# Moving the wait for a head's lower parts from the transposes to its hash, in a fused attention and MLP kernel

## The chip, the cores and the metric

The kernel runs on one core of a Trainium2 chip. Five engines work side by side, each through its own list of instructions: PE (TensorE, matrix products), DVE (VectorE), ACT (ScalarE), POOL (GpSimd) and SP (SyncE, which only issues DMA transfers here). They are held together by semaphores: an instruction adds one when it is done, another waits until the count has reached a number. The metric is the time of one execution on the device, in microseconds (us), lower is better. Before the change three runs took 626.68, 625.34 and 626.88 us, median 626.68.

## What is computed

Attention in which a query sees only the keys of its own hash bucket, and then two MLPs. The attention part, which the change concerns, is for 2 batches, 8 heads, 768 tokens and head size 64:

```python
q_bits = (np.einsum('bhsd,dk->bhsk', q, proj) > 0)     # 6 bits for each token
k_bits = (np.einsum('bhsd,dk->bhsk', k, proj) > 0)
mask = q_bucket[:, :, :, None] == k_bucket[:, :, None, :]
scores = np.where(mask, scale * q @ k.T, -1e9)
attn = softmax(scores)                                 # over the keys
x = attn @ v
```

The 1536 rows of x (512 wide) go through an MLP of width 2048 (h times tanh of softplus of h) and one of width 1024 (softmax-linear unit with a layer norm). All results are float32.

## The kernel before

**Precision.** PE multiplies in a rounded format. Each float32 operand is therefore split into an upper part (its rounded value, `hi`) and a lower part (what is left, `lo`), and a product is made of two or three matmuls.

**Order of the heads.** There are 16 heads, i = 0 to 15. On PE, ACT and DVE two heads make one pass of `attention_loop`: t = 0 and t = 7 are written out, t = 1 to 6 are a hardware loop. POOL and SP have all heads written out. A head has six query tiles of 128 rows, taken in three groups of two, p = 0, 1, 2. The number jj counts tiles within a pass.

**PE in a group** (`body`, L1067 to L1099): the scores of the two tiles of the next group (8 matmuls of 384 columns, `scores`), the wait for the exponentials, 12 transposes of the probabilities of this group (`transposes`, L1003), and the products of the previous group's probabilities with v (`pv`, L1023: 12 matmuls of 256 columns, six key blocks with an upper and a lower matmul each). In group p = 1 PE also computes the hash of head i + 2 (`bit_sums`, L946: 4 matmuls of 384 columns). It does so between the two halves of `pv`; in head 0, behind both halves. The scores of group p = 2 belong already to head i + 1.

**What the hash needs.** The scaled q and k of head i + 2, split into `qk_hi` and `qk_lo`. From head 1 on POOL makes them in `split_qk` (L586 to L607), and counts the lower parts in `s_lo`. In the kernel before, PE waits for `s_lo` of head i + 2 ahead of the transposes of group p = 1 of head i. The hash goes into the PSUM bank that group 0 of the transposes also uses; ACT takes its lower half out (`lower_sums`, L719), DVE compares (`bit`) and, in group p = 2, makes the mark rows (`mark`). The transposes of p = 2 wait until `bit` has read that bank. ACT and DVE run in list order: behind `lower_sums` on ACT stand an exponential and the copy of the products, behind `bit` on DVE a row maximum.

**POOL in a head** (`body` of the gpsimd block): `split_qk(i + 2)`, three instructions; `split_v(i + 1)`, two; `early_split` (weights, even heads) or `split_x` (odd heads), two; `add_pv(i - 1)`, L624, which waits for a transfer named `moved`; in even heads `scale_x`; then the next head.

**SP in a head**: `spread_inverse`; in odd heads the load of a weight block, `w_raw`, 512 KB; `load_v(i + 3)` (L453, waits until POOL has made `split_v(i + 1)`); `move_pv(i - 1)`, the transfer `moved` (L508) for which POOL waits; six transfers that place q and k of head i + 2; `load_qk(i + 4)`; and `place_marks(i + 2)` (L482, waits for DVE's marks), four small transfers. SP issues them strictly in this order.

**The start.** Head 0 is prepared without POOL's `split_qk`. DVE makes two of its mark blocks (L893, counted in `s_mk0`), and `first_scores` on PE waits for both ahead of the second pass of the first two tiles' scores. Meanwhile POOL has copied two parts of head 0 and goes on, as soon as ACT has made its third part, with `split_qk(1)`, `split_v(0)` and then the heads.

Of the kernel before, what the change touches and what calls it, by code (L numbers as in the profile page):

```python
# [35 lines left out]
NHEAD = BATCH * HEADS  # L36
NPAIR = NHEAD // 2
QT = SEQ // P
# [38 lines left out]
def build(nc, qk_t, v, proj, w1, w2, g_ln, ident, factors, inv_rows, out):  # L77
    with ExitStack() as top:
# [256 lines left out]
        with nc.Block() as block:  # L335
# [227 lines left out]
            def _(pool):  # L563
# [109 lines left out]
                pool.wait_ge(s_first, 2)  # L673
                pool.wait_ge(s_first_a, 3)
                split_qk(1, 1, 0)
                split_v(0, 0, 0)
# [249 lines left out]
            def _(pe):  # L926
# [95 lines left out]

                def pv(t, jj, half):  # L1023

# [3 lines left out]
                    if not exists(g, NQ // 2):  # L1028
                        return
                    if half == 0:  # L1030
                        upto(s_pe, pe, g)
                        if isinstance(g, int) and g == 0:

                            pe.wait_ge(s_bit, 2)
                        for k in range(3):
                            pe.wait_ge(s_pl[k], g + 1)
                        pe.wait_ge(s_vl, i + 1)
                    for kt in range(3 * half, 3 * half + 3):
                        w = v_hl[:, s, kt].rearrange("p a d -> p (a d)")
                        for part_ in (pt_hi, pt_lo):  # L1040
# [4 lines left out]
                                                    start=first, stop=fin)  # L1045
                    if half == 1:
                        last.then_inc(s_pv, 1)
# [18 lines left out]
                def body(t):  # L1066
                    for h in range(2):  # L1067
                        for p in range(GROUPS):
# [14 lines left out]
                            if isinstance(i, int) and i == NHEAD - 1 and ahead:  # L1083

                                pe.wait_ge(s_max, NQ)
                                up(pe, 0)
                            if p == 1 and exists(i + 2, NHEAD):

                                if first_head:
                                    pe.wait_ge(c_both, 3)  # L1090
                                pe.wait_ge(s_lo, i + 3)
                            transposes(t, jj, i + 3 if p == 2 else 0)
                            pv(t, jj - 2, 0)
                            if first_head and p == 1:
                                pv(t, jj - 2, 1)
                            if p == 1:
                                for half in range(2):
                                    bit_sums(i + 2, h, half, pair_of(t, jj))
                            if not (first_head and p == 1):  # L1099
                                pv(t, jj - 2, 1)  # L1100
                attention_loop(pe, body)
                up(pe, 1)
                for half in range(2):
                    pv(NPAIR - 1, 2 * QT - 2, half)
                up(pe, 2)
# [438 lines left out]
```

## Time and profile before

| quantity | value |
|---|---|
| median of three runs | 626.68 us (625.34 to 626.88) |
| the profiled execution | 626.08 us, span 623.9 us |
| mean granted TensorE clock | 0.999 of full speed |
| PE busy | 614.5 us, 98% of the span |
| DVE, ACT, POOL busy | 448.1 us, 395.8 us, 206.7 us |
| heads on PE | to about 222 us of the span |

The span runs from the first instruction to the last one; the execution's own time holds 2.2 us more around it. The busy times of the engines overlap each other. PE is the engine to watch: where it works without a pause, a change of another engine moves nothing, and where it pauses, all that comes later on it is late by the pause. All times in the rows below are counted from the start of the span.

### The profile page before, as it was taken

The page shows a single profiled execution, that of the slowest core. Times are in us where ns is not written, and L with a number is a line of the kernel's source. Part 1 is how long each engine was busy: PE and PEld are TensorE (multiplying, and loading weights), DVE is VectorE, ACT ScalarE, POOL GpSimd, SP SyncE. Part 2 cuts the span into 40 slices and gives each one's busy share as a digit, 9 for nine tenths or more (in the row PEclk, how much of TensorE's full clock was granted, in tenths as well). Part 3 has the DMA queues.
Part 4 walks back from the last instruction along what each step waited for, and adds up shares of the span by engine and source line. Part 5 has one row for each costly group of instructions (what it writes and reads, how often), then busy time and mean ns, then how long its engine had stood idle before and what let it go on. Part 6 is the DMA issues. An engine that isn't in the chain of part 4 may idle for free.

```text
span 623.9 us, 10322 instructions
## 1 busy us (share of the span) xinstructions
PE 614.5 (98%) x3361; PEld 536.2 (86%) x3361; DVE 448.1 (72%) x845; ACT 395.8 (63%) x734; POOL 206.7 (33%) x189
## 2 busy tenths in 40 slices
PE   8999999999999999999999999999999999999998
PEld 6999999999999987888888888888888888888886
DVE  6889898989888968976565555676666676756562
ACT  8988888989888866664454444565555355545452
POOL 8458779798777520000000000000000032323330
PEclk9999999999999999999999999999999999999999
DMA  7577878767776322320000000021110023232421
GB/s 205 153 186 186 200 181 207 175 156 185 199 191 159 82 74 79 102 85 18 0 1 0 1 1 1 17 51 50 52 52 17 1 67 101 55 99 52 81 71 51
DMA packets 48548, 56.83 MB, mean 91 GB/s; under 512 B 29896, under 2 KB 33152, under 8 KB 48512
## 3 DMA queue, kind: packets, MB, share of 16 engines
q1 hardware_dynamic: 48224, 56.32, 35.4%
q8 instruction: 19, 0.31, 0.2%
q14 instruction: 17, 0.14, 0.1%
q10 hardware_dynamic: 288, 0.06, 0.1%
HBM read 25.29 MB, written 3.19 MB: 46 GB/s over the span
## 4 chain that ended last, share of the span: by engine, by line
PE 84%; POOL 4%; DMA 3%; issue 3%; SPq 3%; DVE 2%; ACT 1%; DVEq 0%; POOLq 0%; ACTq 0%
PE out L1467 11%; PE h L393 10%; PE acc L1274 7%; PE acc L1276 7%; PE acc L1275 7%; PE h L374 7%; PE h L376 7%; PE h L375 7%; PE probs_t L1017 7%; PE pv_out L1043 6%; PE scores L985 6%; DMA moved<-pv_sb 3%; SPq L482 2%; POOL qk_lo L607 1%; DVE held L865 1%
## 5 line engine op out<-in xcount | busy, mean ns | idle before, releaser
L871 DVE TENSOR_TENSOR pt_lo<-probs_t,pt_hi 128x512 fp32r<-128x512 f32 x144 | 94.2, 681 | 26.6 <-ACT pt_hi L733 26.6
L1319 POOL TENSOR_TENSOR st<-st 128x1 f32<-128x1 f32 x12 | 10.0, 833 | 283.4 <-DVE st L1414 283.4
L1151 ACT ACTIVATE u_sb<-h 128x512 f32<-128x512 f32 x48 | 28.7, 598 | 112.6 <-PE h L376 112.6
L733 ACT ACTIVATE pt_hi<-probs_t 128x512 fp32r<-128x512 f32 x144 | 80.3, 595 | 27.2 <-PE probs_t L1017 27.2
L865 DVE TENSOR_SCALAR_CACHE_REDUCE held<-scores 128x768 f32<-128x768 f32 x96 | 90.6, 945 | 1.6 <-PE scores L985 1.6
L714 ACT ACTIVATE probs<-held,nmax 128x768 f32<-128x768 f32 x96 | 89.9, 937 | 1.4 <-DVE held L865 1.0
L1043 PE MATMUL pv_out<-pt_hi,v_hl 128*128 128x256 f32 x288 | 75.4, 297 | 0.1
L1017 PE MATMUL probs_t<-id_sb,probs 128*128 128x128 f32 x576 | 71.4, 273 | 4.0 <-POOL qk_lo L607 3.5
L1017 PEld LDWEIGHTS probs_t<-id_sb,probs 128*128 128x128 f32 x576 | 64.8, 140 | 8.8 <-issue 6.9
L1043 PE MATMUL pv_out<-pt_lo,v_hl 128*128 128x256 f32 x288 | 71.4, 282 | 0.0
L1229 DVE TENSOR_SCALAR u_sb<-u_sb 128x512 f32<-128x512 f32 x48 | 20.5, 427 | 66.6 <-ACT u_sb L1151 66.6
L985 PE MATMUL scores<-k_hl,q_hh 128*128 128x384 f32 x192 | 64.3, 338 | 0.3 <-DVE held L865 0.3
L985 PE MATMUL scores<-k_hm,q_lm 128*128 128x384 f32 x192 | 64.0, 336 | 0.4 <-DVE q_lm L893 0.4
L1043 PEld LDWEIGHTS pv_out<-pt_lo,v_hl 128*128 128x128 f32 x288 | 55.1, 191 | 0.0
L1043 PEld LDWEIGHTS pv_out<-pt_hi,v_hl 128*128 128x128 f32 x288 | 54.7, 190 | 0.3 <-ACT pv_sb L742 0.3
L1467 PE MATMUL out<-w_late,yt_hi 128*128 128x512 f32 x192 | 47.6, 390 | 0.1
L1234 DVE TENSOR_TENSOR g_lo<-g_sb,g_hi 128x512 fp32r<-128x512 f32 x48 | 33.2, 692 | 19.2 <-ACT g_hi L1168 17.3
L1467 PEld LDWEIGHTS out<-w_late,yt_hi 128*128 128x128 f32 x192 | 35.9, 188 | 7.9 <-issue 0.5
L1274 PE MATMUL acc<-g_hi,w_late 128*128 128x512 f32 x108 | 42.1, 390 | 0.0
L1275 PE MATMUL acc<-g_lo,w_late 128*128 128x512 f32 x108 | 42.0, 389 | 0.0
L1276 PE MATMUL acc<-g_hi,w_late 128*128 128x512 f32 x108 | 42.0, 389 | 0.0
L374 PE MATMUL h<-x_hi,w_late 128*128 128x512 f32 x108 | 42.0, 389 | 0.0
(145 smaller groups left out, 1499.9 us busy)
## 6 DMA issues: line engine op xcount, KB each, us to landing
w_raw<-in_w SPq DMA_DIRECT2D x16, 512.0 KB, 4.5
qk_raw<-in_qk_t SPq DMA_DIRECT2D x15, 384.0 KB, 4.7
q_hh<-qk_hi SPq DMA_DIRECT2D x30, 192.0 KB, 4.5
w_raw<-in_w SPq DMA_DIRECT2D x16, 256.0 KB, 2.6
v_raw<-in_v SPq DMA_DIRECT2D x16, 192.0 KB, 3.8
moved<-pv_sb SPq DMA_DIRECT2D x16, 192.0 KB, 4.3
inv_all<-inv_rows SPq DMA_DIRECT2D x16, 192.0 KB, 4.5
out<-osb SPq DMA_DIRECT2D x12, 256.0 KB, 2.0
```

Source lines behind the costliest of these rows:

```text
L374: nc.tensor.matmul(o, w[0], xs(x_hi, c, kt), start=(kt == 0), stop=False)
L714: nc.scalar.activation(probs[:, jj % 2].rearrange("p (a n) -> p a n", a=2), held[:, jj % 2].rearrange("p (a n) -> p a n", a=2), ACT.Exp, b ...
L733: nc.scalar.activation(blocks(pt_hi, jj, g), bankful(g), ACT.Copy).then_inc(s_ph[g], 1)
L865: nc.vector.tensor_scalar(held[:, j % 2].rearrange("p (a n) -> p a n", a=2), ps[j % 2][:, :, 0:HALF], FLOOR, None, ALU.min, ALU.min, accum ...
L871: nc.vector.tensor_tensor(blocks(pt_lo, jj, g), bankful(g), blocks(pt_hi, jj, g), ALU.subtract).then_inc(s_pl[g], 1)
L985: return nc.tensor.matmul(ps[j % 2][:, half, 0:HALF], q[:, s, qs], k[:, s, cols], start=not lower, stop=bool(lower))
L1017: last = nc.tensor.transpose(ptr[g][:, at, :], probs[:, odd, P * kt:P * kt + P], id_sb[:])
L1043: last = nc.tensor.matmul(po[:, :], w, part_[:, gg, kt].rearrange("p c q -> p (c q)"), start=first, stop=fin)
L1274: nc.tensor.matmul(o, w[0], g_hi[:, m % 2], start=(f == 0), stop=False)
L1275: nc.tensor.matmul(o, w[0], g_lo[:, m % 2], start=False, stop=False)
L1276: last = nc.tensor.matmul(o, w[1], g_hi[:, m % 2], start=False, stop=(f == NF - 1))
L1467: last = nc.tensor.matmul(po2[t % 2][:, :], part_[:, f, :], wpart(NF2 + f, hi, 0), start=(f == 0 and part_ is yt_hi and hi), stop=(f == NF ...
```

## The change

Three edits, all in the attention part.

1. On PE the wait for `s_lo` (and in head 0 for `c_both`) is moved from in front of the transposes of group p = 1 to in front of the hash of that group.
2. `pv` is cut in thirds (two key blocks, 4 matmuls) instead of halves (three key blocks, 6 matmuls). In group p = 1 two thirds now stand ahead of the hash and one behind it; in head 0 all three stand ahead. In the other groups the thirds follow each other as the halves did. The matmuls and their order within `pv` are the same.
3. On POOL a wait for `s_mk0` (both mark blocks of DVE in the start) is added in front of `split_qk(1)`.

```diff
--- before.py
+++ after.py
@@ -672,6 +672,8 @@
                 nc.gpsimd.tensor_copy(q_lm[0:DH, 0, 0:HALF], qk_lo[0:DH, 0, 0:HALF]).then_inc(s_first, 1)
                 pool.wait_ge(s_first, 2)
                 pool.wait_ge(s_first_a, 3)
+
+                pool.wait_ge(s_mk0, 2)
                 split_qk(1, 1, 0)
                 split_v(0, 0, 0)
 
@@ -1020,14 +1022,14 @@
                         elif (odd, kt) == (0, 5):
                             last.then_inc(s_te, 1)
 
-                def pv(t, jj, half):
+                def pv(t, jj, third):
 
                     if jj < 0:
                         t, jj = t - 1, jj + 2 * QT
                     g, i, s, gg = pair_of(t, jj), 2 * t + jj // QT, jj // QT, (jj // 2) % 2
                     if not exists(g, NQ // 2):
                         return
-                    if half == 0:
+                    if third == 0:
                         upto(s_pe, pe, g)
                         if isinstance(g, int) and g == 0:
 
@@ -1035,7 +1037,7 @@
                         for k in range(3):
                             pe.wait_ge(s_pl[k], g + 1)
                         pe.wait_ge(s_vl, i + 1)
-                    for kt in range(3 * half, 3 * half + 3):
+                    for kt in range(2 * third, 2 * third + 2):
                         w = v_hl[:, s, kt].rearrange("p a d -> p (a d)")
                         for part_ in (pt_hi, pt_lo):
                             first = kt == 0 and part_ is pt_hi
@@ -1043,7 +1045,7 @@
                             last = nc.tensor.matmul(po[:, :], w,
                                                     part_[:, gg, kt].rearrange("p c q -> p (c q)"),
                                                     start=first, stop=fin)
-                    if half == 1:
+                    if third == 2:
                         last.then_inc(s_pv, 1)
 
                 def keep_warm(count):
@@ -1084,24 +1086,29 @@
 
                                 pe.wait_ge(s_max, NQ)
                                 up(pe, 0)
-                            if p == 1 and exists(i + 2, NHEAD):
-
-                                if first_head:
-                                    pe.wait_ge(c_both, 3)
-                                pe.wait_ge(s_lo, i + 3)
                             transposes(t, jj, i + 3 if p == 2 else 0)
                             pv(t, jj - 2, 0)
                             if first_head and p == 1:
                                 pv(t, jj - 2, 1)
+                                pv(t, jj - 2, 2)
+                            elif p == 1:
+                                pv(t, jj - 2, 1)
                             if p == 1:
+
+                                if first_head:
+                                    pe.wait_ge(c_both, 3)
+                                if exists(i + 2, NHEAD):
+                                    pe.wait_ge(s_lo, i + 3)
                                 for half in range(2):
                                     bit_sums(i + 2, h, half, pair_of(t, jj))
+                            else:
+                                pv(t, jj - 2, 1)
                             if not (first_head and p == 1):
-                                pv(t, jj - 2, 1)
+                                pv(t, jj - 2, 2)
                 attention_loop(pe, body)
                 up(pe, 1)
-                for half in range(2):
-                    pv(NPAIR - 1, 2 * QT - 2, half)
+                for third in range(3):
+                    pv(NPAIR - 1, 2 * QT - 2, third)
                 up(pe, 2)
```

How the instructions of PE stand, first at the transposes of group p = 1 in the loop, before the change (`qk_lo_ready` is the semaphore `s_lo`, `act_exp` tells of exponentials, `dve_probs_lo` that a bank of transposes has been read):

```order
L985 MATMUL scores<-k_hm,q_lm 128x384
L1091 ISA
L69 REGISTER_ALU [waits act_exp,qk_lo_ready]
L1017 MATMUL probs_t<-id_sb,probs 128x128 [waits dve_probs_lo0]
L1017 MATMUL probs_t<-id_sb,probs 128x128 x3
```

and after it:

```order
L987 MATMUL scores<-k_hm,q_lm 128x384
L69 REGISTER_ALU [waits act_exp]
L1019 MATMUL probs_t<-id_sb,probs 128x128 [waits dve_probs_lo0]
L1019 MATMUL probs_t<-id_sb,probs 128x128 x3
L1019 MATMUL probs_t<-id_sb,probs 128x128 [waits dve_probs_lo1]
```

The wait for `qk_lo_ready` is gone from the register instruction in front of the transposes; the line numbers are two higher because of the added lines.

The same group further on, from the second product matmul to the last matmul of the hash, before (`p_both` and `p_up` are the hash matrices):

```order
L1043 MATMUL pv_out<-pt_lo,v_hl 128x256
L1043 MATMUL pv_out<-pt_hi,v_hl 128x256
L1043 MATMUL pv_out<-pt_lo,v_hl 128x256
L1043 MATMUL pv_out<-pt_hi,v_hl 128x256
L1043 MATMUL pv_out<-pt_lo,v_hl 128x256
L951 REGISTER_ALU
L954 MATMUL probs_t<-qk_hi,p_both 128x384 [waits dve_probs_lo0]
L955 MATMUL probs_t<-qk_lo,p_up 128x384
L954 MATMUL probs_t<-qk_hi,p_both 128x384
L955 MATMUL probs_t<-qk_lo,p_up 128x384
```

and after:

```order
L1045 MATMUL pv_out<-pt_lo,v_hl 128x256
L1045 MATMUL pv_out<-pt_hi,v_hl 128x256
L1045 MATMUL pv_out<-pt_lo,v_hl 128x256
L1045 MATMUL pv_out<-pt_hi,v_hl 128x256
L1045 MATMUL pv_out<-pt_lo,v_hl 128x256
L1045 MATMUL pv_out<-pt_hi,v_hl 128x256
L1045 MATMUL pv_out<-pt_lo,v_hl 128x256
L1101 REGISTER_ALU
L953 REGISTER_ALU [waits qk_lo_ready]
L956 MATMUL probs_t<-qk_hi,p_both 128x384 [waits dve_probs_lo0]
L957 MATMUL probs_t<-qk_lo,p_up 128x384
```

Eight product matmuls stand ahead of the hash now instead of six, and the hash has the wait for `qk_lo_ready` in front of it.

POOL in the start, the last two copies for head 0 and the split of head 1, as a difference:

```order
 L670 COPY k_hm<-qk_hi 64x768 [waits qk_hi_ready,first_qk_hi_half,proj_both_ready]
 L672 COPY q_lm<-qk_lo 64x384 [waits first_qk_lo_half]
-L602 TENSOR_SCALAR qk_raw<-qk_raw,signs_sb 128x768 [waits qk_loaded_1,act_first_parts,pool_first_parts]
+L602 TENSOR_SCALAR qk_raw<-qk_raw,signs_sb 128x768 [waits dve_first_marks,qk_loaded_1,act_first_parts,pool_first_parts]
 L605 CAST qk_hi<-qk_raw 128x768 [waits pool_qk_scaled]
```

The order on POOL is the same; its first `split_qk` has one more semaphore to wait for.

## Rows read from the trace of the kernel before

**Rows 1.** The page: busy us, share of the span and instructions of each engine.

```profile
PE 614.5 (98%) x3361; PEld 536.2 (86%) x3361; DVE 448.1 (72%) x845; ACT 395.8 (63%) x734; POOL 206.7 (33%) x189
```

**Rows 2.** Who waited for whom, all engines: us in total, times, longest.

```profile
POOL x_f L624 <- DMA moved<-pv_sb: 35.2, 13, 7.6
...
PE probs_t L1017 <- POOL qk_lo L607: 3.5, 6, 0.7
```

**Rows 3.** PE in order of time: start, duration, what [idle before <- releaser].

```profile
8.33 0.41 PE L985 MATMUL scores<-k_hm,q_lm 128*128 128x384 f32 x1 [0.40 <-DVE q_lm L893]
...
15.40 0.34 PE L985 MATMUL scores<-k_hm,q_lm 128*128 128x384 f32 x1
16.19 1.50 PE L1017 MATMUL probs_t<-id_sb,probs 128*128 128x128 f32 x12 [0.45 <-issue]
...
29.67 1.47 PE L1017 MATMUL probs_t<-id_sb,probs 128*128 128x128 f32 x12
...
98.24 1.53 PE L1017 MATMUL probs_t<-id_sb,probs 128*128 128x128 f32 x12 [0.57 <-POOL qk_lo L607]
...
100.31 0.43 PE L954 MATMUL probs_t<-qk_hi,p_both 128*128 128x384 f32 x1
...
111.33 0.34 PE L985 MATMUL scores<-k_hm,q_lm 128*128 128x384 f32 x1
...
111.51 1.53 PE L1017 MATMUL probs_t<-id_sb,probs 128*128 128x128 f32 x12
...
193.66 0.54 PE L1017 MATMUL probs_t<-id_sb,probs 128*128 128x128 f32 x3 [0.71 <-POOL qk_lo L607]
```

**Rows 4.** DVE and POOL in the start, in order of time.

```profile
6.78 0.47 DVE L893 TENSOR_SCALAR k_hm<-bits,factors_sb 12x384 fp32r<-12x384 f32 x1
7.01 1.01 POOL L602 TENSOR_SCALAR qk_raw<-qk_raw,signs_sb 128x768 f32<-128x768 f32 x1 [0.23 <-ACT k_hl L772]
7.28 0.95 DVE L893 TENSOR_SCALAR q_lm<-bits,factors_sb 12x384 fp32r<-12x384 f32 x1
...
14.24 1.85 POOL L607 TENSOR_TENSOR qk_lo<-qk_raw,qk_hi 128x768 fp32r<-128x768 f32 x1
...
14.85 1.28 DVE L871 TENSOR_TENSOR pt_lo<-probs_t,pt_hi 128x512 fp32r<-128x512 f32 x2
```

**Rows 5.** POOL over two heads, in order of time.

```profile
137.02 1.84 POOL L607 TENSOR_TENSOR qk_lo<-qk_raw,qk_hi 128x768 fp32r<-128x768 f32 x1
...
145.35 1.85 POOL L624 TENSOR_TENSOR x_f<-pv_sb,moved 64x768 f32<-64x768 f32 x1 [2.26 <-DMA moved<-pv_sb]
...
153.83 2.41 POOL L653 TENSOR_TENSOR we_lo<-w_raw,we_hi 128x1024 fp32r<-128x1024 f32 x1
158.19 1.84 POOL L624 TENSOR_TENSOR x_f<-pv_sb,moved 64x768 f32<-64x768 f32 x1 [1.95 <-DMA moved<-pv_sb]
...
164.33 1.83 POOL L607 TENSOR_TENSOR qk_lo<-qk_raw,qk_hi 128x768 fp32r<-128x768 f32 x1
```

**Rows 6.** SP's issues, and POOL's instruction that waits for the first move.

```profile
85.25 0.43 SPq L538 DMA_DIRECT2D w_raw<-in_w  x1
...
86.25 0.53 SPq L508 DMA_DIRECT2D moved<-pv_sb  x1
...
92.22 1.86 POOL L624 TENSOR_TENSOR x_f<-pv_sb,moved 64x768 f32<-64x768 f32 x1 [3.87 <-DMA moved<-pv_sb]
...
139.01 0.44 SPq L538 DMA_DIRECT2D w_raw<-in_w  x1
...
140.85 0.53 SPq L508 DMA_DIRECT2D moved<-pv_sb  x1
```

**Rows 7.** ACT and DVE in group p = 1 of a head without a pause of PE.

```profile
113.61 1.07 ACT L733 ACTIVATE pt_hi<-probs_t 128x512 fp32r<-128x512 f32 x2
114.71 0.49 ACT L728 ACTIVATE marks<-probs_t 56x384 f32<-56x384 f32 x1
115.63 0.55 DVE L839 TENSOR_TENSOR bits<-probs_t,marks 56x384 f32<-56x384 f32 x1
117.14 0.60 ACT L733 ACTIVATE pt_hi<-probs_t 128x512 fp32r<-128x512 f32 x1 [0.47 <-PE probs_t L1017]
```

## The prediction

> **What bounds the kernel now.** I read the page's busy times first. PE is busy for 614.5 of 623.9 us [rows 1], so only a pause of PE can be won, or work taken from it, and the change takes none away. The list of waits comes second: PE waited 3.5 us, six times, for the lower parts of a head (`qk_lo`), and POOL, which makes them, itself waited 35.2 us for the transfer `moved` [rows 2]. The reader is to see a ring: PE waits for POOL, POOL for a transfer, and the transfer for what SP had to issue before it. Third I read PE in order of time, to measure the pauses from start to start, since the list leaves out short ones.
>
> A head without a pause takes 13.27 us: the transposes of group p = 1 start at 98.24 in head 6 and at 111.51 in head 7, and the last score matmul stands only 0.18 before the latter [rows 3]. From the same place in head 1, 29.67, to head 13, 193.66, there are 163.99 us for 12 heads, and 12 x 13.27 is 159.24. So 4.75 us are pauses in front of these transposes [rows 3]. Two more pauses lie in the start: 0.40 at 8.33, where PE waits for DVE's mark block, and one at 16.19, where the transposes start 0.79 behind the last score matmul instead of 0.18, so 0.61 [rows 3]. The releaser of the latter reads "issue", but POOL's `qk_lo` of head 2 ends at 14.24 + 1.85 = 16.09 [rows 4], 0.10 before it. That is the wait which is moved.
>
> **The wait on PE, heads 2 to 13: 4.75 us.** The hash now starts at the earliest 2.31 us behind the start of the transposes: 2.07 as before (98.24 to 100.31) [rows 3], and two more product matmuls, 0.24. A wait of 0.7 to 0.9 fits under this, in one head. The question is whether POOL falls further behind from head to head once PE no longer waits for it. POOL's round over two heads took 27.30 us, from the end of one `qk_lo` at 138.86 to the end of the next but one at 166.16 [rows 5]; PE without pauses wants 26.54. A fixed round would lose 0.76 each time and eat up the 2.31 in three rounds. I take it that the round is not fixed. It holds 2.26 + 1.95 = 4.21 of waiting for `moved` [rows 5], and this becomes shorter when PE is ahead. The move that SP issued 1.00 behind a weight block was taken up by POOL 5.97 later (86.25 to 92.22); the one issued 1.84 behind its weight block, 4.50 later (140.85 to 145.35) [rows 5, 6]. Weight block and marks are issued as PE progresses, the move only when POOL has split v: the further PE is ahead of POOL, the longer ago the other transfers were issued. If the first move lands 1.1 earlier again, the same step as between those two in size, and the second is taken up soon behind `we_lo` (that ends at 156.24; with 0.35 between two instructions 1.6 before 158.19) [rows 5], the round is 27.30 - 1.1 - 1.6 = 24.6, less than PE needs. This 24.6 is an estimate, but half of the 2.7 would do. So POOL settles within the 2.31, and all 4.75 are won. Bounds: nothing of it is lost by a POOL that keeps up; a fixed round takes 2.4 of it back (first rival).
>
> The Trainium skill says in "DMA: Bandwidth & Descriptors", section on queues, rings and completion order, that each DMA engine takes the descriptors of one issuing engine in the order of its ring. By that rule a move queues behind the bytes issued before it, which agrees with 5.97 against 4.50 in the rows. It speaks for the shorter round, and would leave the sum as it is.
>
> **The wait on PE, head 0: 0.61 us.** Without it the transposes start right behind the scores. Next late would be DVE's two `pt_lo`, which end at 14.85 + 1.28 = 16.13 [rows 4]: the last four of the twelve transposes need them. PE comes to these about 1 us after its start, so at 16.09 when all is 0.45 earlier (next part), and DVE is then done at 15.68. No new wait. A little further on the same speed meets a tighter place: the transposes of p = 2 wait for DVE's `bit`, which follows a chain over ACT that starts only with the hash. I set 0.2 against the gain for that, an estimate.
>
> **The wait on POOL: 0.45 us.** The two mark instructions of DVE are alike, yet the first took 0.47 and the second 0.95, and POOL's multiplication of 128x768 from 7.01 to 8.02 lies over the second [rows 4]. PE waited 0.40 for it [rows 3]. With POOL held back the second should take 0.47 too: between 0.40 and 0.48, I take 0.45. Below nothing is excluded as long as PE's next needs of POOL are met. POOL's list is late by 0.8 then (7.01 to about 7.8). Behind the held instruction stand the lower parts of head 1, then v of head 0, then head 2. In PE's and POOL's order of time the lower parts of head 1, 10.82 before, come at 11.6, and PE takes them for the second hash (L939, 13.03 before) at 12.6, so 1 us is left. Head 2's, 16.09, come at 16.9, and PE's hash asks for them from 15.13 + 1.5 + 1.4 = 18.0 on. SP's placing of head 1 is late by the same 0.8; its last transfer, issued at 12.8 then and landing 4.1 later as before, is there at about 17, and PE needs it at 18.6.
>
> The Trainium skill, "SBUF — State Buffer", section "Who interferes with whom", calls the port pair of DVE and GpSimd an exclusive lock, so the mark should stand still until 8.02 and end at 8.49; the row says 8.23. By either the change wins the same here. The same section would have DVE's later reads from PSUM untouched by POOL, so the 0.8 later split would harm none.
>
> **Thirds instead of halves: nothing.** The matmuls are the same. The hash ends 0.24 later in the group, so ACT's `lower_sums`, which began right behind its predecessor (113.61 + 1.07, then 114.71), begins up to 0.24 later, and so do the exponential and the copy behind it. What hides it: ACT stood idle for 0.47 before its next transposes at 117.14, and DVE began its `bit` at 115.63, 0.43 after `lower_sums` was over [rows 7]. With that cover gone it is 14 x 0.24 = 3.4 us.
>
> **The sum.** 4.75 + 0.61 + 0.45 - 0.2 = 5.6. The profiled execution took 626.08 us, 2.2 of it outside the span, and comes to 620.5. It lay 0.6 under the median of the runs, 626.68, so the median comes to 621.1. After the heads PE works on without a long pause, so the gain is carried to the end.
>
> **Rivals.**
>
> *POOL keeps its own pace.* The round stays 27.30 whatever PE does, because `moved` is bound by its own bytes. Then the lower parts of head 15 come as before, only earlier by the start's 1.06: those for which PE waited until 193.66 [rows 3] come at 192.6, and PE can start the transposes of head 13 no earlier than 2.31 before that, so at 190.3 instead of 193.66. The gain is 3.4, the time 623.3. For it: pauses that end with POOL's `qk_lo` stand at heads as far apart as 6 and 13 [rows 3]. Against it: 5.97 and 4.50 for the same move.
>
> *ACT becomes late.* The 0.24 is not hidden: 626.68 - 5.6 + 3.4 = 624.5. Against it speaks that ACT is idle in every group.
>
> *The start's wait gives nothing*, since DVE's 0.95 has another cause: 621.6.
>
> *Slower: the moves collide with the weights.* If with the new phase the move is always issued 1 us behind the weight block, as in head 5, each round takes 27.30 + 1.47 = 28.77 instead of the 27.33 of now (163.99 / 6). Over six rounds these are 8.6, less the 2.31 and the 1.06: 5.3 slower, 632. It decides from the point where that distance falls under about 1.5 us in most odd heads. Against it: POOL behind PE makes it grow.
>
> **How the numbers follow.** The forecast has 0.72, by itself 620.3 to 622.2. POOL's own pace 0.12, ACT 0.06, the start without effect 0.05, the collision 0.05. What a measurement of this kernel tells from no change is about 0.3%, 1.9 us; the limits are 624.8 and 628.6. The first two rivals lie on the faster side of that but close to it, and both together would be within it, so faster has 0.84, same 0.11, slower 0.05. The range goes from 619.9, where the marks and the hash of head 0 give their full amount and a run falls as low as the lowest of the three before, to 624.4, which takes in the first rival and nearly the second.
>
> **What would show it.** Right: PE has no idle time of over 0.2 in front of group p = 1's transposes nor in front of the hash, the same place in heads 1 and 13 lies 159.3 apart, POOL's `qk_lo` ends up to 1 us behind the start of PE's transposes and stays there, and the second mark instruction takes 0.47. Wrong: waits for `qk_lo` at the hash (L956) from head 5 or so on, growing; a wait of PE for ACT's exponentials or DVE's bits in group p = 2; a PE pause before head 1's first scores.

## The result

The changed kernel takes 618.9 us (median of four runs, 618.76 to 619.22) against 626.32 us before (four runs, 625.34 to 626.88). The ratio is 0.9884, with a 95% interval from 0.9867 to 0.9901, so it is 1.2% faster. The forecast was 621.1 us. It had the direction right and, for its main term, the mechanism; the size was too small: 7.4 us were won, 5.6 forecast, and 618.9 lies below the range, which ended at 619.9.

The page of the changed kernel, busy times and the chain that ended last:

```profile
PE 611.0 (99%) x3361; PEld 535.8 (87%) x3361; DVE 449.3 (73%) x845; ACT 396.3 (64%) x734; POOL 206.2 (33%) x189
...
PE 98%; ACT 0%; issue 0%; DVE 0%; POOL 0%; POOLq 0%
```

PE is busy for 3.5 us less than in [rows 1], with the same number of instructions, and the others nearly as long as before. The chain now consists of PE for 98%, and POOL and the transfers are gone from it. The list of waits, PE's own part:

```profile
PE probs_t L1055 <- POOL x_f L564: 1.1, 1, 1.1
PE scores L987 <- issue: 0.8, 1, 0.8
PE scores L987 <- DVE held L867: 0.3, 1, 0.3
PE acc L1281 <- DVE g_lo L1241: 0.2, 1, 0.2
```

The entry "PE probs_t <- POOL qk_lo", 3.5 us in [rows 2], does not stand here any more. New is one wait of 0.8 us in front of scores. PE in order of time, the lines that answer to [rows 3] (head 0 and the new pause, the transposes of group p = 1 of heads 1, 7 and 13, and the hash of head 7):

```profile
14.94 1.47 PE L1019 MATMUL probs_t<-id_sb,probs 128*128 128x128 f32 x12
...
18.21 0.34 PE L957 MATMUL probs_t<-qk_lo,p_up 128*128 128x384 f32 x1
19.39 0.41 PE L987 MATMUL scores<-k_hl,q_hh 128*128 128x384 f32 x1 [0.84 <-issue]
...
29.15 1.47 PE L1019 MATMUL probs_t<-id_sb,probs 128*128 128x128 f32 x12
...
107.98 1.47 PE L1019 MATMUL probs_t<-id_sb,probs 128*128 128x128 f32 x12
110.25 0.34 PE L956 MATMUL probs_t<-qk_hi,p_both 128*128 128x384 f32 x1
...
186.76 1.47 PE L1019 MATMUL probs_t<-id_sb,probs 128*128 128x128 f32 x12
```

From head 1 to head 13 there are 157.61 us now, instead of 163.99: 6.38 us, where the forecast had 4.75. A head takes 13.13 us on the average, less than the 13.27 that I had taken for a head without a pause. The first head of the window came 0.52 earlier (29.15 against 29.67), where the forecast had 0.86. By head 13 PE is 6.90 us ahead, the spans differ by 7.1 (616.8 against 623.9), so what was won in the heads is carried to the end. What is left of the pauses between the scores inside the heads comes to 0.26 us; it is looked at under "Weights behind v".

POOL did keep up, and its round did become shorter. The lower parts for heads 9 and 10, and the move in head 5:

```profile
82.62 0.43 SPq L538 DMA_DIRECT2D w_raw<-in_w  x1
84.47 0.53 SPq L508 DMA_DIRECT2D moved<-pv_sb  x1
88.81 1.86 POOL L624 TENSOR_TENSOR x_f<-pv_sb,moved 64x768 f32<-64x768 f32 x1 [2.10 <-DMA moved<-pv_sb]
...
133.26 1.84 POOL L607 TENSOR_TENSOR qk_lo<-qk_raw,qk_hi 128x768 fp32r<-128x768 f32 x1
141.79 1.85 POOL L624 TENSOR_TENSOR x_f<-pv_sb,moved 64x768 f32<-64x768 f32 x1 [2.43 <-DMA moved<-pv_sb]
145.62 1.85 POOL L607 TENSOR_TENSOR qk_lo<-qk_raw,qk_hi 128x768 fp32r<-128x768 f32 x1
```

In head 5 the weight block was issued 1.85 us ahead of the move instead of 1.00, and the move was taken up after 4.34 us instead of 5.97 [rows 6]. Over heads 2 to 13 POOL's `qk_lo` end between 0.1 before and 1.4 behind the start of the transposes' first weights, always at least 0.9 before the hash.

### The profile page after: what moved, and what is told of

Read it like the earlier page. It is cut to its first block, busy times and chain, and to the rows that moved or that the text cites. A ratio compares the mean times of both kernels' runs of the same rounds, so it can differ in the third digit from the quotient of the medians.

```text
span 616.8 us, 10312 instructions
## 1 busy us (share of the span) xinstructions
PE 611.0 (99%) x3361; PEld 535.8 (87%) x3361; DVE 449.3 (73%) x845; ACT 396.3 (64%) x734; POOL 206.2 (33%) x189
## 4 chain that ended last, share of the span: by engine, by line
PE 98%; ACT 0%; issue 0%; DVE 0%; POOL 0%; POOLq 0%
PE pv_out L1045 11%; PE scores L987 11%; PE out L1474 11%; PE h L393 11%; PE probs_t L1019 10%; PE acc L1281 7%; PE acc L1282 7%; PE acc L1283 7%; PE h L374 7%; PE h L375 7%; PE h L376 7%; PE probs_t L956 1%; PE probs_t L957 1%; PE probs_t L1055 1%; ACT w_late L1140 0%
## 5 line engine op out<-in xcount | busy, mean ns | idle before, releaser
L1281 PE MATMUL acc<-g_hi,w_late 128*128 128x512 f32 x108 | 42.1, 390 | 0.0
L374 PE MATMUL h<-x_hi,w_late 128*128 128x512 f32 x108 | 42.0, 389 | 0.0
L376 PE MATMUL h<-x_hi,w_late 128*128 128x512 f32 x108 | 42.0, 389 | 0.0
```

The source lines that it names most:

```text
L374: nc.tensor.matmul(o, w[0], xs(x_hi, c, kt), start=(kt == 0), stop=False)
L376: last = nc.tensor.matmul(o, w[1], xs(x_hi, c, kt), start=False, stop=(kt == KT - 1))
L1281: nc.tensor.matmul(o, w[0], g_hi[:, m % 2], start=(f == 0), stop=False)
```

## The experiments

Each kernel was timed beside the kernel before on the same chip; ratios are to that. "PE's group with the hash" is the time from the first score matmul of group p = 1 to that of p = 2, read from PE in order of time.

### The edits one by one

**The two edits on PE alone.** The line `pool.wait_ge(s_mk0, 2)` is taken out of the changed kernel.

> The two edits on PE alone; POOL splits head 1 as early as before. Theory A (the wait on POOL is worth its 0.4 us): DVE's second mark block takes 0.95 us again, PE's second score pass starts about 0.4 us later than in the changed kernel, and all stays 0.4 later: 619.3 us. Rival B (the wait on POOL wins nothing, because PE stops in front of head 1's first scores anyway until head 1's marks have landed, 19.39 us in the changed kernel, and holding POOL back only made SP issue its loads later, right ahead of those marks): head 1's first scores start at 19.4 us or earlier and the time is 618.9 us or less.

Measured: 618.96 us, ratio 0.9881 (0.9864 to 0.9897), the same as the changed kernel. DVE's second mark block takes 0.95 us again and PE waits 0.31 for it, so the first half of theory A holds. But head 1's first scores come at 18.92 here, without a pause, and at 19.39 in the changed kernel. Rival B holds: the third edit is worth nothing in the whole.

**The wait on POOL alone.**

```diff
                 pool.wait_ge(s_first_a, 3)
+                pool.wait_ge(s_mk0, 2)
                 split_qk(1, 1, 0)
```

> The wait on POOL alone, PE as before. Theory A: first scores' second pass 0.4 us earlier, nothing lost later on: 625.9 us. Rival B: the 0.4 us are gone again at the latest at head 1's first scores or in the pauses for the lower parts (which come 0.8 us later at head 2): 626.3 us, no difference.

Measured: 627.13 us, ratio 1.0013 (1.0003 to 1.0022): if anything slower. PE in order of time:

```profile
15.35 0.34 PE L986 MATMUL scores<-k_hm,q_lm 128*128 128x384 f32 x1
17.53 1.50 PE L1018 MATMUL probs_t<-id_sb,probs 128*128 128x128 f32 x12 [1.84 <-issue]
```

The transposes of head 0 start 2.18 behind the scores instead of 0.79 [rows 3]. POOL's lower parts of head 2 end at 17.43 instead of 16.09, and PE still waits for them in front of the transposes. Of these 1.34 us, 0.36 lie in front of PE's first scores already (7.36 instead of 7.00), and 0.98 are the wait on POOL, more than the 0.8 of the prediction. So without the moved wait the edit costs time, and neither theory had it as slower.

**The order of products and hash alone**, with the wait for the lower parts in front of the transposes:

```diff
+                            if p == 1 and exists(i + 2, NHEAD):
+                                if first_head:
+                                    pe.wait_ge(c_both, 3)
+                                pe.wait_ge(s_lo, i + 3)
                             transposes(t, jj, i + 3 if p == 2 else 0)
...
                             if p == 1:
-                                if first_head:
-                                    pe.wait_ge(c_both, 3)
-                                if exists(i + 2, NHEAD):
-                                    pe.wait_ge(s_lo, i + 3)
                                 for half in range(2):
```

> Products in thirds with eight ahead of the hash, and the wait on POOL, but PE waits for the lower parts in front of the transposes as before. Theory A: the 0.10 us at the hash go, the pauses in front of the transposes stay or grow, since POOL's ring then sets the pace: 624.5 to 625.9 us, and PE's pauses for the lower parts are 0.5 to 1 us in most heads. Rival B (the order of products and hash alone brings most of the gain): below 622 us.

Measured: 626.81 us, ratio 1.0009 (0.9999 to 1.0019). Nothing is won without moving the wait. PE's groups with the hash take 4.8 to 6.3 us behind head 0, since it waits for POOL, and from head 1 to head 13 there are 164.11 us against the 163.99 of the kernel before: what is won at the hash is waited for POOL. The result is 0.9 us above the upper end of theory A, which fits the loss at head 0, where the transposes start 1.04 later than before.

**The moved wait without the thirds**: six products ahead of the hash. Of the changed kernel this line of `pv` and, with it, the calls go back to halves:

```diff
-                    for kt in range(2 * third, 2 * third + 2):
+                    for kt in range(3 * half, 3 * half + 3):
```

> Wait at the hash and wait on POOL as in the changed kernel, but the products in halves: six ahead of the hash. Theory A (in the kernel before the hash of each head also waited about 0.10 us for DVE's lower parts of transposed bank 0, and two more products cover that): the hash starts 2.07 to 2.08 us behind the transposes again, the group with the hash takes 4.93 instead of 4.83 us, 14 heads give 1.3 to 1.4 us: 620.3 us. Rival B (the 0.10 us belong to the wait for the lower parts that stood in front of the transposes, which is gone here too): 4.83 us, 618.9 us.

Measured: 620.0 us, ratio 0.9895 (0.9879 to 0.9912), and 4.92 to 4.94 us for most groups with the hash instead of 4.83; from head 1 to head 13 there are 158.76 us instead of 157.61. Theory A holds. PE and DVE in order of time in head 7:

```profile
109.11 1.47 PE L1018 MATMUL probs_t<-id_sb,probs 128*128 128x128 f32 x12
111.14 0.43 PE L955 MATMUL probs_t<-qk_hi,p_both 128*128 128x384 f32 x1
...
110.38 0.69 DVE L872 TENSOR_TENSOR pt_lo<-probs_t,pt_hi 128x512 fp32r<-128x512 f32 x1 [0.34 <-ACT pt_hi L734]
```

DVE's `pt_lo` of the first bank of transposes ends at 110.38 + 0.69 = 111.07 and the hash follows at 111.14: it writes into that bank and has to wait until DVE has read it. The same stands in the kernel before, in head 7:

```profile
113.59 0.43 PE L954 MATMUL probs_t<-qk_hi,p_both 128*128 128x384 f32 x1
...
112.83 0.69 DVE L871 TENSOR_TENSOR pt_lo<-probs_t,pt_hi 128x512 fp32r<-128x512 f32 x1 [0.47 <-ACT pt_hi L733]
```

Here `pt_lo` ends at 113.52, and the hash starts 0.07 later. In the changed kernel `pt_lo` ends at 109.94 and the hash starts at 110.25, behind its eighth product. With six products the 0.10 us do not show as idle time: the first hash matmul starts right behind the last product, 0.12 after it, but its weights are loaded only 0.05 behind the end of `pt_lo`, and it takes 0.43 instead of 0.34.

### How many products ahead of the hash

**Four.** The second third stands behind the hash.

```diff
-                            elif p == 1:
-                                pv(t, jj - 2, 1)
                             if p == 1:
...
-                            else:
-                                pv(t, jj - 2, 1)
                             if not (first_head and p == 1):
+                                pv(t, jj - 2, 1)
                                 pv(t, jj - 2, 2)
```

> The changed kernel with four instead of eight product matmuls ahead of the hash (wait for the lower parts at the hash). Theory A (the hash cannot start before DVE has read transposed bank 0, 2.19 us behind the start of the transposes; six products leave 0.10 us of it open, four leave 0.35): the group with the hash takes 5.15 to 5.2 us instead of 4.83, so about 4.6 us more: 623.5 us. Rival B (no such wait): 618.9 us, or a few tenths more where the lower parts come late.

Measured: 623.34 us, ratio 0.9945 (0.9929 to 0.9962), and 5.15 us in most groups with the hash. That is theory A in both numbers:

```profile
109.95 1.47 PE L1019 MATMUL probs_t<-id_sb,probs 128*128 128x128 f32 x12
111.96 0.44 PE L956 MATMUL probs_t<-qk_hi,p_both 128*128 128x384 f32 x1
...
111.21 0.69 DVE L873 TENSOR_TENSOR pt_lo<-probs_t,pt_hi 128x512 fp32r<-128x512 f32 x1 [0.27 <-ACT pt_hi L735]
```

The last line is DVE's `pt_lo` of that group; it ends at 111.90 and the hash starts at 111.96. So the hash starts about 2.0 us behind the transposes at the earliest, however few products stand ahead of it. With four, six and eight products the group takes 5.15, 4.93 and 4.83 us: each pair of product matmuls that is left out costs more than the one before, as it must where a wait grows under less cover.

**All twelve.**

```diff
                             elif p == 1:
                                 pv(t, jj - 2, 1)
+                                pv(t, jj - 2, 2)
                             if p == 1:
```

The third behind the hash goes. In the groups without a hash the order stays as it was.

> The changed kernel with all twelve product matmuls ahead of the hash. Theory A (ACT and DVE have just enough cover: the hash is 0.48 us later in the group, ACT is idle about that long, and the transposes of the next group find DVE's bits ready by about 0.1 us): 618.9 us within 0.4. Rival B (the ACT rival of the prediction: a later hash delays ACT, DVE's bits and with them the next transposes): a wait for the bits in each head, 0.2 to 0.4 us, 621.5 to 624 us.

Measured: 619.72 us, ratio 0.9885 (0.9868 to 0.9901), where the kernel before took 626.96 on the same chip; the changed kernel's ratio is 0.9884. A head takes 13.15 us on the average against 13.11 (by the starts of the transposes' weights in heads 2 to 9). ACT and DVE bear even another 0.48 us of delay of the hash, for 0.04 per head. The ACT rival of the prediction is out.

### What sets the pause at head 1's first scores

**Head 2's v behind head 1's marks.**

```diff
                 load_qk(3, 1)
-                load_v(2, 0)
...
                             place_marks(i + 1, 1 - h)
+                            load_v(2, 0)
```

> The changed kernel, but SP issues the load of head 2's v (192 KB) behind head 1's four mark transfers instead of ahead of them. Theory A (PE's new pause in front of head 1's first scores is the wait for head 1's marks, and these land late because the loads that the wait on POOL delayed stand right ahead of them): the pause of about 1.0 us shrinks by 0.5 to 1.0 us, 618.0 to 618.4 us. Rival B (the marks need their 2 to 3 us whatever is ahead of them, or it is another wait): the pause stays, 618.9 us.

> The kernel with head 2's v loaded behind head 1's marks, a second time, beside the changed kernel. Theory A (the pause of about 1 us at head 1's first scores is gone and stays gone to the end): 0.5 to 1.0 us below the changed kernel. Rival B (the time that is won there is lost again in later waits): equal within 0.2 us.

> The changed kernel as it is, beside the next one on the same chip, in which head 2's v is loaded behind head 1's marks. Its pause at head 1's first scores is 0.8 to 1.0 us again: 618.9 to 619.2 us.

In the changed kernel ACT shows what PE waited for at 19.39, since its own instruction was released at the same time and names the transfer:

```profile
19.29 0.48 ACT L730 ACTIVATE marks<-probs_t 56x384 f32<-56x384 f32 x1 [0.89 <-DMA k_hm<-marks]
```

SP's queue ahead of these marks, in the changed kernel:

```profile
13.61 0.59 SPq L446 DMA_DIRECT2D qk_raw<-in_qk_t  x1
14.25 0.46 SPq L453 DMA_DIRECT2D v_raw<-in_v  x1
15.19 1.68 SPq L482 DMA_DIRECT2D k_hm<-marks  x2
```

and in the kernel with the two edits on PE alone:

```profile
12.74 0.60 SPq L446 DMA_DIRECT2D qk_raw<-in_qk_t  x1
13.38 0.49 SPq L453 DMA_DIRECT2D v_raw<-in_v  x1
15.73 1.69 SPq L482 DMA_DIRECT2D k_hm<-marks  x2
```

With the wait on POOL, 576 KB of loads are issued right ahead of the marks; without it they are issued 0.9 us earlier, although the marks come 0.5 later, and no pause is seen. From the end of the marks' issue to ACT's release there are 2.42 us in the changed kernel; without the wait on POOL the marks are there within 1.5. With the load of v behind the marks they are there within 1.6, and the pause is gone:

```profile
18.65 0.34 PE L957 MATMUL probs_t<-qk_lo,p_up 128*128 128x384 f32 x1
18.88 0.41 PE L987 MATMUL scores<-k_hl,q_hh 128*128 128x384 f32 x1
```

In time: 618.59 us, ratio 0.987 (0.9853 to 0.9886), the first time. The second time, beside the changed kernel on one chip, 619.01 (618.0 to 620.04) against 619.15 (618.67 to 619.63), ratios 0.9873 and 0.9872. The changed kernel has its pause again there, the other one has none. The trace of that second run has PE 0.58 us ahead of the changed kernel in the last head, 210.05 against 210.63 at its last scores, but the runs' own spread is as wide as that. So the cause of the pause is shown, and the gain from taking it away, half a microsecond, is not: no version here beats the changed kernel by more than the measurement tells.

**The same without the wait on POOL.** Both changes: the line on POOL out, v's load moved.

> Both edits on PE, head 2's v loaded behind head 1's marks, and no wait on POOL. Theory A (the wait on POOL is worth its 0.4 us once the marks of head 1 land in time): DVE's second mark block takes 0.95 us, the third pass of scores starts 0.4 us later after DVE's first comparison than with the wait, no pause at head 1's first scores, and the time is 0.3 to 0.5 us above that of the same kernel with the wait (618.6 us): 619.0 us. Rival B (the wait on POOL is worth nothing): 618.6 us or less.

Measured: 619.21 us, ratio 0.9888 (0.9872 to 0.9905), against 618.59 and 619.01 us for the version with the wait, each on another chip. Theory A had forecast 619.0, rival B 618.6 or less. The intervals of the ratios overlap. DVE's second mark block in this kernel, and in the changed one:

```profile
7.99 0.86 DVE L894 TENSOR_SCALAR q_lm<-bits,factors_sb 12x384 fp32r<-12x384 f32 x1
```

```profile
7.14 0.47 DVE L895 TENSOR_SCALAR q_lm<-bits,factors_sb 12x384 fp32r<-12x384 f32 x1
```

So the wait on POOL does free DVE's block, as the prediction said; the changed kernel pays it back at head 1's first scores. Counted from PE's first scores, the transposes of group p = 1 in head 1 start after 22.23 us here, and after 21.65 and 21.43 in the two runs with the wait. In the traces the wait is thus worth 0.6 to 0.8 us once the marks land in time. In the whole time it is not shown, since the runs spread by as much.

### What makes POOL's round shorter

**Weights behind v.** In odd heads SP waits for POOL's split of v before it issues the weight block.

```diff
                             upto(s_el, sp, t)
+                            sp.wait_ge(s_vl, min(i + 2, NHEAD))
                             sp.dma_start(w_raw[:, 0, :], w1[t]).then_inc(wld[0], 16)
```

> The changed kernel, but in odd heads SP waits for POOL's split of v before it issues the weight block too, so that the 512 KB always stand right ahead of v's load and of the move. Theory A (POOL's ring gets shorter than PE's pace only because the weight block is issued earlier as PE gets ahead): the move in odd heads is taken up 5.6 to 6 us after its issue instead of 4.1 to 4.8, each round of two heads is over 1 us longer, POOL falls behind until PE waits for the lower parts at the hash again: 621 to 624 us. Rival B (the time of the move does not depend on it, or POOL's ring has room for it): 618.9 us and no wait at the hash.

Measured: 619.94 us (619.1 to 621.17), ratio 0.9891 (0.9872 to 0.991). Theory A comes near its number in head 3 alone, where the move was taken up after 5.51 us. In the odd heads from 5 to 11 it took 4.67 to 4.88 us, not 5.6 to 6. Rival B is wrong as well, for PE has pauses, only not where either theory looked for them. Some 1.4 us of them stand between scores, with no wait at the hash. PE, DVE and POOL in head 3 and 4:

```profile
68.28 0.44 PE L988 MATMUL scores<-k_hl,q_hh 128*128 128x384 f32 x1 [0.31 <-DVE held L868]
...
65.13 1.56 DVE L859 TENSOR_SCALAR marks<-bits,factors_sb 56x384 fp32r<-56x384 f32 x1
67.28 0.94 DVE L868 TENSOR_SCALAR_CACHE_REDUCE held<-scores 128x768 f32<-128x768 f32 x1
...
64.65 1.83 POOL L625 TENSOR_TENSOR x_f<-pv_sb,moved 64x768 f32<-64x768 f32 x1 [3.80 <-ACT pv_sb L745]
```

DVE's mark instruction takes 1.56 us where it needs 0.47. It started at 65.13 inside POOL's addition, which ended at 66.48, and was over at 66.69. The row maximum behind it is late and PE waits for that. This gives POOL's lag an end: PE is held by DVE, and DVE by POOL's addition. In the traces of all kernels with the moved wait, eleven in number, the lower parts of heads 4 to 15 end at most 1.2 us behind the first of the transposes, and the hash stands 2.0 us or more behind the same transpose. Here they come to 1.18 to 1.20 us six times, and never further.

The changed kernel is touched by this already. DVE, POOL and PE in head 12:

```profile
170.16 1.08 DVE L858 TENSOR_SCALAR marks<-bits,factors_sb 56x384 fp32r<-56x384 f32 x1
171.83 0.94 DVE L867 TENSOR_SCALAR_CACHE_REDUCE held<-scores 128x768 f32<-128x768 f32 x1
...
170.12 0.91 POOL L602 TENSOR_SCALAR qk_raw<-qk_raw,signs_sb 128x768 f32<-128x768 f32 x1
...
172.85 0.43 PE L987 MATMUL scores<-k_hl,q_hh 128*128 128x384 f32 x1
173.12 0.34 PE L987 MATMUL scores<-k_hm,q_lm 128*128 128x384 f32 x1
```

The row maximum ends at 172.77, and the score matmul that has to wait for it takes 0.43 instead of 0.34. With head 2, where 0.17 are lost in the same way, this is the 0.26 us between scores that was named above.

**Weights behind the move.** The weight block is issued behind the move and the spread of the inverse sums; the same three lines are taken out in front of them.

```diff
                         move_pv(before, 1 - h)
                         spread_inverse_2(before, 1 - h, pair)
+                        if h == 1 and exists(t, NEARLY + 1):
+                            upto(s_el, sp, t)
+                            sp.dma_start(w_raw[:, 0, :], w1[t]).then_inc(wld[0], 16)
```

> The changed kernel, but in odd heads SP issues the weight block (512 KB) behind the move and the spread of the inverse sums. Theory A (a move is taken up the later, the more bytes were issued shortly ahead of it): in odd heads POOL takes it up 3.4 to 4.0 us after its issue instead of 4.3 to 4.8. Rival B (the weight block ahead does not matter): 4.3 to 4.8 as before. In both PE has no wait for the lower parts, so 618.9 us within 0.5, unless the weights come late for POOL, which then would wait in front of their split.

Measured: 625.34 us (ten runs from 622.98 to 629.14), ratio 0.9994 (0.9971 to 1.0017). The move:

```profile
59.70 0.55 SPq L508 DMA_DIRECT2D moved<-pv_sb  x1
...
63.25 1.85 POOL L624 TENSOR_TENSOR x_f<-pv_sb,moved 64x768 f32<-64x768 f32 x1 [1.32 <-DMA moved<-pv_sb]
```

It is taken up after 3.55 us in head 3, and after 3.25 to 4.39 in the later odd heads up to 13, against 4.34 to 5.29 in the changed kernel. So theory A's direction holds: with the weight block out of the way 0.4 to 1.6 us are gained in each odd head. The moves of the even heads from 4 on take longer in return, 4.08 to 4.80 us against 3.81 to 4.16. And the time is nearly that of the kernel before. In the profiled execution (624.19 us) PE waits 2.6 us in three heads for marks to land:

```profile
75.01 0.43 PE L987 MATMUL scores<-k_hl,q_hh 128*128 128x384 f32 x1 [1.81 <-DMA k_hm<-marks]
```

PE waits at head 5's first scores for marks that SP had issued by 70.55. The 512 KB now stand ahead of the placing transfers, the next load and these marks, and their harm has moved there; that the marks are late by them alone was not tested. The other part is DVE. PE waits 1.6 us for its row maximum, in three heads, the longest behind this mark:

```profile
38.89 2.08 DVE L858 TENSOR_SCALAR marks<-bits,factors_sb 56x384 fp32r<-56x384 f32 x1
...
38.90 1.84 POOL L607 TENSOR_TENSOR qk_lo<-qk_raw,qk_hi 128x768 fp32r<-128x768 f32 x1
```

Both theories had excluded a longer time, unless the weights came late for POOL.

What stays open is how much of a move's time belongs to which transfer ahead of it. At the same 1 us between weights and move it took 5.6 to 6.0 us in heads 3, 5 and 7 of the kernel before and 4.7 to 4.9 in the kernel with the weights behind v. In the kernel before, the marks' transfers were issued just ahead of the weights, and in the other one there was a gap between them. But that gap, 2.8 us from the last mark transfer to the weights instead of 1.3, stands in head 3 too, where the move took 5.5 us. So this distance alone does not explain it, and no run set the marks apart.

## Why the prediction was right or wrong

**The wait moved to the hash, heads 2 to 13: mechanism right, size too small.** Pauses of 4.75 us were forecast to go, and 6.38 went. The step that failed is "a head without a pause takes 13.27 us"; it takes 13.11. Head 6 to 7, which I took for that, held two short losses that the list of waits does not name. One is the hash's wait for DVE's `pt_lo`, 0.10 in each head. The halves show it (4.93 against 4.83 us a group, 1.1 us in the whole time), and the four products, where it grows to 0.32. The other belongs to the wait for POOL's `qk_lo`. The transposes of head 6, which stand behind such a wait, take 1.53 us [rows 3] instead of the 1.47 they take without one. Head 7 was no head without that wait either: the lower parts end at 111.38, and the weights of the transposes begin 0.12 later, the same distance as in all the heads with a long pause. Together these are the 0.16 by which 13.27 is too long, 1.9 us in 12 heads; 0.3 of them the changed kernel loses again, most of it between scores to DVE. The right pace was to be had from the matmuls' own intervals: three groups of 4.14 and a hash of 0.70 are 13.12.

**"Thirds instead of halves: nothing": wrong.** This is the same term seen from the other side. I looked for what a later hash makes late, on ACT, and not for what it waits for itself. In the order excerpt its wait `dve_probs_lo0` was there to be read. The thirds are worth 1.1 us, but only together with the moved wait: alone with the wait on POOL they gave 626.81 us.

**POOL's round gets shorter: right, with a reason that is half right.** POOL's lower parts came up to 1.2 us behind the first transpose, and PE never waited at the hash. The round of two heads took 25.9 to 26.6 us instead of 27.30; the estimated 24.6 never came up, since PE's own pace of 26.2 is enough to keep it. The first rival, a POOL with its own pace, and 623.3 us, is out: between heads 4 and 15 `qk_lo` came in 145.2 us instead of 149.9. The weight block matters (weights behind the move), but its distance alone does not give 5.97 (weights behind v). The slower rival, a collision of moves and weights, did not come by itself. With the distance held at 0.9 us in the last but one experiment it cost 1 us, and not the 13 between 618.9 and the rival's 632. It also assumed that the lag could grow without end, while DVE's mark holds PE back before that.

**The wait on PE, head 0: right in itself, paid back later.** The transposes start 0.17 behind the last scores, at 14.94, and no `pt_lo` holds them. **The wait on POOL: 0.45 forecast, nothing measured.** DVE's block took 0.47 as forecast. The step "SP's placing of head 1 is late by the same 0.8; its last transfer is there at about 17, and PE needs it at 18.6" failed. The placing did land at 16.93. But the step counted only those six transfers and not the marks, which SP issues behind two loads that are late by the same 0.8. PE stood still from about 18.4 to 19.39, which is one of the signs that the prediction had named for being wrong, a pause before head 1's first scores. Of 1.06 us in the two steps, 0.2 set aside, 0.52 were left at head 1, and 0.22 of these lie in front of the first scores already, at 6.78 instead of 7.00. That start lies anywhere from 6.78 to 7.50 in these kernels, so it is no part of the change.

**ACT becomes late: out**, as shown with all twelve products ahead of the hash. **The sum and the range.** The terms' errors have both signs: 1.6 us too little in the heads, 0.3 too much in the start, so the smaller one hid a part of the larger. The kernel before measured 626.32 instead of the 626.68 that the sum starts from, which is scatter. The lower end of the range, 619.9, was set from the same 13.27, so it could not hold the case in which this number itself was too large. By the conditions that it names it comes to 619.5 (625.34 less 5.84), which does not hold 618.9 either.

The Trainium skill's rule in "DMA: Bandwidth & Descriptors" (section on queues, rings and completion order), that each DMA engine takes one issuer's descriptors in ring order, would also have spoken of the marks: they are small, and they landed late behind 576 KB of loads. By that rule, the trace agrees. The Trainium skill, "SBUF — State Buffer", section "Who interferes with whom", has the shared port pair as an exclusive lock. The marks in the heads agree with a lock, 66.69 being 0.21 behind the end of POOL's addition. But they have not their whole 0.47 left to do by then, as in the start, where the end was 8.23 and not 8.49; the last section has the count.

## What to carry to other kernels

Take the pace of an engine without pauses from the intervals of its own instructions, not from the best stretch of the trace, and compare each start with the end of every instruction that its wait names: pauses of 0.1 us are in no list and are repeated in each pass. When a wait is moved behind other work, look at what else the delayed instruction waits for, since more work in front covers that too. An instruction that two engines' work can hold up, like DVE's mark here, belongs in such a comparison too. When an engine is held back in one place, follow its lateness through every queue that it feeds to the smallest transfer at the end of it, not only to the large ones.

## What the runs showed of the hardware

DVE's mark instruction, which reads and writes SBUF, is held up by an instruction of POOL that it meets, and takes up to 2.08 us then instead of 0.47. Here it is, 14 times in a run, least, median and most nanoseconds, before the change:

```profile
L856 DVE TENSOR_SCALAR marks<-bits,factors_sb x14: 466/510/1067, 26.7 to 203.5; 56x384 fp32r<-56x384 f32 x14
```

in the changed kernel:

```profile
L858 DVE TENSOR_SCALAR marks<-bits,factors_sb x14: 467/724/1100, 26.1 to 196.5; 56x384 fp32r<-56x384 f32 x14
```

and with the weights behind v:

```profile
L859 DVE TENSOR_SCALAR marks<-bits,factors_sb x14: 465/906/1561, 26.1 to 197.6; 56x384 fp32r<-56x384 f32 x14
```

In the 14 traces there are 196 such marks. 136 of them took more than 0.48 us, and every one of these ended 0.19 to 0.24 us behind the end of an instruction of POOL. All 196 have the same shape, so the length of a mark follows from where it starts in POOL's instruction. It acts the other way as well: POOL's multiplication of 128x768 takes 0.90 to 0.92 us where no mark is near (54 times), and up to 1.14 where it starts while a mark runs. DVE's instructions that read from PSUM are not touched: `pt_lo` takes 0.64 to 0.69 us in the changed kernel, inside an instruction of POOL (62 times) as well as where POOL rests (15 times).

I had expected the change of POOL's phase to act on PE through semaphores alone. It also acts through DVE, whose marks get longer when POOL's work drifts over them; in the changed kernel that costs PE 0.26 us, in heads 2 and 12, and in the other heads DVE has room for it. And small transfers can land over 4 us after their issue with large ones ahead of them (marks of 18 KB in the last experiment, issued by 70.55, PE released at 75.01), so that a transfer of 18 KB is not always a short one.
